# Attention preparation in a fused attention, mixture-of-experts and dense kernel: sign bits and k rows one tile later, two k-bit buffers, and a launch in other PSUM banks with VectorE constants

**Profile.** One profiled execution on the slowest core, in us unless ns is written; L12 is line 12 of the kernel. 1 busy time (PEld: TensorE's weight loads), 2 busy tenths in 40 slices (PEclk: granted clock), 3 DMA queues, 4 the chain that ended last, 5 costly groups with the idle time before them and its releaser, 6 DMA issues.

```text
span 978.1 us, 16497 instructions
## 1 busy us (share of the span) xinstructions
PE 925.1 (95%) x5082; PEld 758.2 (78%) x5083; DVE 429.4 (44%) x839; ACT 363.7 (37%) x790; POOL 506.7 (52%) x643
## 2 busy tenths in 40 slices
PE   4999999999999199999999999999899999999997
PEld 3787777777777188888888888887688878887886
DVE  3677787787775712632222222222444333332222
ACT  2577777777776112212222222222122222222221
POOL 5465677777781268988856565569891100000000
PEclk9999999999999589999999999999899999999999
DMA  7323124333101436787742424244431110001001
GB/s 193 119 49 75 42 62 105 106 71 96 42 17 45 149 103 230 230 312 235 237 170 86 171 86 172 86 172 157 155 110 44 44 43 23 22 1 44 1 1 43
DMA packets 101924, 101.41 MB, mean 104 GB/s; under 512 B 69664, under 2 KB 69664, under 8 KB 101344
## 3 DMA queue, kind: packets, MB, share of 16 engines
q1 hardware_dynamic: 90112, 72.74, 24.0%
q0 software_dynamic: 4400, 14.42, 4.8%
q10 hardware_dynamic: 7344, 13.37, 3.9%
HBM read 78.24 MB, written 22.28 MB: 103 GB/s over the span
## 4 chain that ended last, share of the span: by engine, by line
PE 68%; DVE 2%; ACT 1%; issue 1%; DMA 0%; ACTq 0%; POOL 0%; DVEq 0%; POOLq 0%
PE h_ps L1306 5%; PE h_ps L1308 5%; PE h_ps L1307 5%; PE y_ps L1353 5%; PE y_ps L1355 5%; PE y_ps L1354 5%; PE d_ps L1427 4%; PE d_ps L1429 4%; PE d_ps L1428 4%; PE g_ps L1404 4%; PE g_ps L1406 4%; PE g_ps L1405 4%; PE ht_ps L1338 2%; PE o_ps L1218 1%; PE xgt_ps L1296 1%; PE pt_ps L1208 1%
## 5 line engine op out<-in xcount | busy, mean ns | idle before, releaser
L575 POOL TENSOR_TENSOR w<-w_raw,w 128x1024 fp32r<-128x1024 f32 x72 | 172.8, 2400 | 6.0
L482 POOL TENSOR_SCALAR w<-w_raw 128x1024 fp32r<-128x1024 f32 (+1 forms) x88 | 87.4, 994 | 91.3 <-PE y_ps L1355 73.9
L1063 DVE TENSOR_TENSOR ht_lo<-ht_ps,ht_hi 128x512 fp32r<-128x512 f32 x56 | 36.1, 686 | 219.0 <-ACT ht_hi L810 219.0
L722 ACT ACTIVATE probs<-sc_ps,stats 128x768 f32<-128x768 f32 x96 | 95.3, 992 | 12.3 <-DVE stats L881 11.8
L879 DVE TENSOR_REDUCE one_max<-sc_ps 128x1 f32<-128x768 f32 x96 | 91.9, 957 | 12.2 <-PE sc_ps L1197 9.5
L1306 PE MATMUL h_ps<-w,xt_hi 128*128 x224 | 91.5, 408 | 0.1
L819 ACT ACTIVATE y_sb<-y_ps 128x512 f32<-128x512 f32 x28 | 16.7, 598 | 198.8 <-PE y_ps L1355 198.8
L1353 PE MATMUL y_ps<-w,ht_hi 128*128 x224 | 88.0, 393 | 2.2 <-DVE ht_lo L1063 2.2
L1308 PE MATMUL h_ps<-w,xt_lo 128*128 x224 | 88.6, 395 | 0.0
L1307 PE MATMUL h_ps<-w,xt_hi 128*128 x224 | 88.4, 395 | 0.0
L1355 PE MATMUL y_ps<-w,ht_lo 128*128 x224 | 88.0, 393 | 0.0
(11 more groups left out here) (193 smaller groups left out, 1805.1 us busy)
## 6 DMA issues: line engine op xcount, KB each, us to landing
w_raw<-in_moe_w SPq DMA_DIRECT2D x32, 1024.0 KB, 5.2
y_slots<-y_sb ACTq DMA_DIRECT2D x28, 256.0 KB, 2.0
x_slots<-x_sb SPq DMA_DIRECT2D x26, 256.0 KB, 2.8
k_in<-in_k SPq DMA_DIRECT2D x32, 192.0 KB, 3.0
q_in<-in_q SPq DMA_DIRECT2D x32, 192.0 KB, 3.3
xg<-x_slots ACTq DMA_DIRECT2D x23, 256.0 KB, 3.3
w_raw<-in_moe_w_in SPq DMA_DIRECT2D x4, 1024.0 KB, 4.7
w_raw<-in_moe_w_out SPq DMA_DIRECT2D x4, 1024.0 KB, 5.3
```

The lines of the kernel that those rows point to most:

```text
L575: G.tensor_tensor(lo, src, hi.bitcast(F32), ALU.subtract).then_inc(w_sem, 1)
```

**Starting point.**

| what | before |
|---|---|
| time, median of 3 (lowest to highest) | 979.75 us (974.79 to 979.99) |
| the profiled execution: time, span | 979.79 us, 978.1 us |
| TensorE busy over the span | 925.1 us (95%) |
| GpSimd, VectorE, ScalarE busy | 506.7, 429.4, 363.7 us |
| TensorE busy in 0 to 30 us | 15.28 us |
| TensorE busy in 110 to 210 and 210 to 310 us | 98.68 and 99.31 us |
| last matmul of attention begins | 316.5 us |
| the experts' first product begins | 342.5 us |

**Task.**

```python
batch, n_heads, seq, head_dim = (2, 8, 768, 64)          # proj is 64 x 6
q_bits = (np.einsum('bhsd,dk->bhsk', q, proj) > 0)
k_bits = (np.einsum('bhsd,dk->bhsk', k, proj) > 0)
mask = q_bucket[:, :, :, None] == k_bucket[:, :, None, :]
scores = np.where(mask, scale * np.matmul(q, k.transpose(0, 1, 3, 2)), -1e9)
attn = np.exp(scores - max); attn = attn / (sum + 1e-09)
x = np.matmul(attn, v)                                    # then the experts, then the dense layer
```

**Patch.** Sign bits and k rows: at step g, `bit_values` and `bits` now take tile g + 8 instead of g + 9, and `set_k_rows` takes g + 7 instead of g + 8. `kbits` has two buffers. `turn` waits for the bits of the tile three before it.

The launch: turned tiles go through the banks of `pt_ps` and `o_ps`, and projections alternate between `prep_ps` and a bank of `sc_ps`. The scores of steps 0 and 1 are made between the last launch tiles. VectorE fills nine constants that GpSimd filled; GpSimd makes the rest of the routing tables in the first four steps of the loop. TensorE starts after the identity matrix alone and waits for the projection only before its first use.

```diff
-            kbits = sb(a, "kbits", [P, PAIR])
+            kbits = sb(a, "kbits", [P, 2, PAIR])
...
+        def bits_at(s):
+
+            if isinstance(s, int) and s == 7:
+                return pt_ps[:, 1, 0:PAIR]
+            return sc_ps[:, 1, 1, 0:PAIR] if isinstance(s, int) and s < 9 and s % 2 else prep_ps[:, PAIR:]
+
+        def first_turn_at(s):
+
+            return o_ps[:, 0:PAIR] if s % 3 == 2 else pt_ps[:, s % 3, 0:PAIR]
...
-            G.memset(x_sb[:, TT - 1, :], 0.0).then_inc(zero_sem, 1)
...
+            pool.wait_ge(cleared, 9)
             pool.wait_ge(proj_in_sem, 32)
...
-                copy(k2[D:P, par, cols], kbits[D:P, :], PENALTY).then_inc(kfix_sem, 1)
+                copy(k2[D:P, par, cols], kbits[D:P, p % 2, :], PENALTY).then_inc(kfix_sem, 1)
...
-                    if not (last and r + 8 >= 12) and (r + 8) % 6 < 3:
-                        set_k_rows(g + 8, (r + 8) % 6, (r + 8) // 6 % 2, 2 * it + (r + 8) // 6)
+                    if not (last and r + 7 >= 12) and (r + 7) % 6 < 3:
+                        set_k_rows(g + 7, (r + 7) % 6, (r + 7) // 6 % 2, 2 * it + (r + 7) // 6)
+                    if first and r < 4:
+                        route_table((r + 2) % 4)
...
             for s in range(10):
-                raw_copy(s, s % 6, sc_ps[:, s // 2 % 2, s % 2, 0:PAIR])
+                raw_copy(s, s % 6, first_turn_at(s))
...
-                    after(dve, kfix_sem, 2 * (3 * h + p))
+                    after(dve, kfix_sem, 2 * (3 * h + p - (1 if p else 0)))
...
-            dve.wait_ge(consts_sem, 7)
-            dve.wait_ge(route_consts, 15)
+            for dst, value in ((x_sb[:, TT - 1, :], 0.0), (one_max[:], 1.0), (proj_st[:].bitcast(F32), 0.0), (turn_w[:, :, 0:D], 0.0),
+                               (lg[:], 0.0), (ones[:], 1.0), (tri[:], 1.0), (keep[:], 1.0), (ones_e[:], 1.0)):
+                V.memset(dst, value).then_inc(cleared, 1)
+            dve.wait_ge(cleared, 9)
+            dve.wait_ge(consts_sem, 6)
...
-                    if not (last and r + 9 >= 12):
-                        bits(g + 9, (r + 9) % 6, (r + 9) // 6 % 2, 2 * it + (r + 9) // 6)
+                    if not (last and r + 8 >= 12):
+                        bits(g + 8, (r + 8) % 6, (r + 8) // 6 % 2, 2 * it + (r + 8) // 6)
...
-                after(pe, raw_sem, s - 3)
+                after(pe, raw_sem, s - 2)
...
-                bits_read(s - 2, (p - 2) % 6, h if p >= 2 else h - 1)
+                bits_read(s - 3, (p - 3) % 6, h if p >= 3 else h - 1)
...
-                if isinstance(s, int) and (s < 9 or s == STEPS - 1):
+                if isinstance(s, int) and s < 8:
+                    bits_read(s - 2, (p - 2) % 6, h if p >= 2 else h - 1)
+                elif isinstance(s, int) and s >= STEPS - 2:
+                    pe.wait_ge(raw_sem, STEPS)
                     bits_read(s - 1, (p - 1) % 6, h if p else h - 1)
                 else:
-                    pe.wait_ge(raw_sem, s + 2)
+                    pe.wait_ge(raw_sem, s + 3)
...
             pe.wait_ge(ident_sem, 1)
-            pe.wait_ge(proj_sem, 4)
-            pe.wait_ge(route_consts, 15)
-            for s in range(12):
+            for s in range(11):
                 if s < 10:
                     first_turn(s, s % 6, s // 6)
+                if s == 3:
+                    pe.wait_ge(proj_sem, 4)
                 if s >= 3:
                     bit_values(s - 3, (s - 3) % 6, (s - 3) // 6, (s - 3) // 6)
+                if s == 7:
+                    scores(0, 0, 0)
+                if s == 9:
+                    bits_read(5, 5, 0)
+                    scores(1, 1, 0)
+            bits_read(7, 1, 1)
             pe.wait_ge(raw_sem, 10)
-            scores(0, 0, 0)
-            scores(1, 1, 0)
...
-                    if not (last and r + 9 >= 12):
-                        bit_values(g + 9, (r + 9) % 6, (r + 9) // 6 % 2, 2 * it + (r + 9) // 6)
+                    if not (last and r + 8 >= 12):
+                        bit_values(g + 8, (r + 8) % 6, (r + 8) // 6 % 2, 2 * it + (r + 8) // 6)
```

More of the change, by code:

```diff
@@ L241, in build @@
         scaled = sem("outputs_scaled")
-        zero_sem, zero_fill, route_in, route_consts = sem("zeros_made"), sem("pad_rows_zeroed"), sem("route_inputs"), sem("route_consts")
+        cleared, zero_fill, route_in, route_consts = sem("constants_cleared"), sem("pad_rows_zeroed"), sem("route_inputs"), sem("route_consts")
         softexp_sem, soft_sem, both_sem, rank_sem = sem("noise_exp"), sem("noise_scale"), sem("choices_made"), sem("ranks_made")
@@ L414, in _ @@
                 sp.dma_start(noise_sb[:], noise.rearrange("(t p) e -> p t e", p=P)).then_inc(route_in, 16)
-            sp.wait_ge(zero_sem, 1)
+            sp.wait_ge(cleared, 1)
             for t in range(2 * N // P, SLOT_TILES):
@@ L482, in copy @@
                 return G.tensor_scalar(dst, src, by, 1.0, ALU.mult, ALU.mult)
-            G.memset(x_sb[:, TT - 1, :], 0.0).then_inc(zero_sem, 1)
             G.memset(ident[:], 0.0).then_inc(consts_sem, 1)
             G.memset(q_off[:], 1.0).then_inc(consts_sem, 1)
-            G.memset(one_max[:], 1.0).then_inc(route_consts, 1)
             G.memset(k_off[:], 1.0).then_inc(consts_sem, 1)
-            G.memset(proj_st[:].bitcast(F32), 0.0).then_inc(consts_sem, 1)
-            pool.wait_ge(consts_sem, 4)
+            pool.wait_ge(consts_sem, 3)
             G.affine_select(out=ident[:], in_=ident[:], compare_op=ALU.not_equal, fill=1.0, base=0,
@@ L498, in _ @@
                             pattern=[[0, 1]], channel_multiplier=-1).then_inc(consts_sem, 1)
-            pool.wait_ge(consts_sem, 6)
+            pool.wait_ge(consts_sem, 5)
             G.affine_select(out=q_off[:], in_=q_off[:], compare_op=ALU.is_ge, fill=0.0, base=D + 2 * BITS - 1,
                             pattern=[[0, 1]], channel_multiplier=-1).then_inc(consts_sem, 1)
+            G.iota(iota_e[:], pattern=[[1, E]], base=0, channel_multiplier=0, allow_small_or_imprecise_dtypes=True).then_inc(route_consts, 1)
+            G.iota(iota_t[:], pattern=[[P, TT]], base=0, channel_multiplier=0, allow_small_or_imprecise_dtypes=True).then_inc(route_consts, 1)
+            G.iota(iota_s[:], pattern=[[1, SLOT_TILES]], base=0, channel_multiplier=0, allow_small_or_imprecise_dtypes=True).then_inc(route_consts, 1)
+            pool.wait_ge(cleared, 9)
             pool.wait_ge(proj_in_sem, 32)
             copy(proj_hi[:], proj_in[:]).then_inc(consts_sem, 1)
-            pool.wait_ge(consts_sem, 8)
+            pool.wait_ge(consts_sem, 7)
             for c in range(2):
@@ L510, in _ @@
                 pool.wait_ge(proj_sem, 2 * c + 2)
[L513 to L538, removed]
+            def route_table(i):
+                if i == 0:
+                    G.affine_select(out=tri[:], in_=tri[:], compare_op=ALU.is_gt, fill=0.0, base=0,
+                                    pattern=[[1, P]], channel_multiplier=-1).then_inc(route_consts, 1)
+                    pool.wait_ge(route_consts, 3)
+                    G.memset(iota_t[:, 0:1], -1.0).then_inc(route_consts, 1)
+                    G.memset(keep[:, :, 0:1], 0.0).then_inc(route_consts, 1)
+                elif i == 1:
+                    G.iota(lanes[:], pattern=[[1, P]], base=0, channel_multiplier=0, allow_small_or_imprecise_dtypes=True)
+                    G.iota(slot_tiles[:], pattern=[[1, SLOT_TILES]], base=0, channel_multiplier=0, allow_small_or_imprecise_dtypes=True)
+                    G.iota(token_ids[:].rearrange("p (c t) -> p c t", c=2), pattern=[[0, 2], [P, TT]], base=0, channel_multiplier=1,
+                           allow_small_or_imprecise_dtypes=True).then_inc(token_consts, 1)
+                else:
+                    half = i - 2
+                    if half:
+                        pool.wait_ge(route_consts, 4)
+                    G.affine_select(out=turn_w[:, :, 0:D], in_=turn_w[:, :, 0:D], compare_op=ALU.not_equal, fill=1.0, base=-half * D,
+                                    pattern=[[0, H], [-1, D]], channel_multiplier=1).then_inc(route_consts, 1)
@@ L606, in _ @@
                     set_k_rows(s - 2, s - 2, 0, 0)
+            set_k_rows(6, 0, 1, 1)
             pool.wait_ge(split_sem, 9)
-            set_k_rows(6, 0, 1, 1)
-            set_k_rows(7, 1, 1, 1)
             def body(it, first, last):
@@ L893, in bits @@
                 cols = slice(p % 3 * PAIR, (p % 3 + 1) * PAIR)
+                src = bits_at(s)
                 dve.wait_ge(bits_sem, s + 1)
                 if p >= 3:
-                    V.tensor_scalar(q2[D:P, par, cols], prep_ps[D:P, PAIR:], 0.0, q_off[D:P, 0:1], ALU.is_gt, ALU.subtract).then_inc(qbits_sem, 1)
+                    V.tensor_scalar(q2[D:P, par, cols], src[D:P], 0.0, q_off[D:P, 0:1], ALU.is_gt, ALU.subtract).then_inc(qbits_sem, 1)
                 else:
-                    after(dve, kfix_sem, 2 * (3 * h + p))
```

(33 more changed lines are left out.)

**Estimate beforehand.** The prediction took TensorE to bound the attention stage, its savings shifting everything behind it. 8 us in the launch plus 6 us in the loop made 14 us: 979.75 − 14, about 966 us, between 959 and 972.

**Outcome.** The edit saved 1.3% of the run time.

The kernel after takes 964.92 us, the median of 4 runs (964.02 to 967.91), against 979.76 us before (974.79 to 979.99). The ratio is 0.987, with a 95% interval of 0.984 to 0.990: 14.8 us less. The profiled execution took 964.12 us, with a span of 962.4 us.

A forecast was written before the change was run, and what follows sets the result against it.

The forecast's parts named there:

- 8 us in the launch: Launch: third scores, at 28.71 us before, should come near 20.7 us, 8 us gained.
- 6 us in the loop: Loop: 4.0 us of projection waits for GpSimd's split and some 2 us of turn waits go away.
- The first matmul can start near 5.5 us, 3.5 us earlier: Launch start: TensorE need not wait for GpSimd's last routing table, only for the first k rows; 3.5 us gained.
- Alternating banks shorten the interval of 1.44 us to some 1.2 us, 2 us in all: Launch tiles: projections no longer wait for VectorE's reading in the same bank; 2 us over eight tiles.
- Scores among the launch tiles start the softmax 2.5 us earlier: Launch: first scores made among the last tiles, instead of behind them, start the softmax chain some 2.5 us earlier.
- The split's waits of 4.0 us and some 2 us behind the single k-bit buffer go away, 6 us: Loop: one tile more of distance removes projections' split waits; turn waits above about 0.27 us each also go.
- What the change keeps: about 0.27 us of each turn: Loop turns: about 0.27 us of each wait, VectorE's reading of the previous step's bits, stays.
- GpSimd, late with the moved tables, could give it all back: First loop steps: late splits bring 4 us of softmax waits, about 980 us; chance 0.10 for within 0.5%.

**Why the prediction was right.**

The main cause of the 14.8 us is that sign bits and k rows are made one tile later. This half alone, on the kernel before, shortened the loop by 4.82 us (235.44 to 230.62 us) and brought the third scores, the first that wait for a softmax, 2.15 us earlier: 6.97 us together. (It took 968.6 us, 10.0 us below the runs of before in its series; 1.8 us of this lie in the first loop steps, in which TensorE's clock rose sooner.) The early start is the second cause: undoing it in the kernel after moved the third scores back by 3.48 us and the time up to 968.4 us. Putting all launch projections back into one bank cost 1.55 us from the first matmul to the third scores, and putting the scores back behind the tiles 0.64 us, each in a kernel whose clock also moved at another time. These pieces, measured on different kernels, add up to 12.6 us; the profiles of before and after show 7.85 us in the launch and 4.8 us in the loop, 12.7 us. The prediction gave 966 us from 8 us in the launch and 6 us in the loop.

- *The first matmul can start near 5.5 us, 3.5 us earlier* (from 9.20 us that would be 3.7 us). Right: 6.03 us, 3.17 us earlier, released by the k rows. Nothing behind it hid the delay: with the constants as before, the first matmul was 3.18 us later and the third scores 3.48 us.
- *Alternating banks shorten the interval of 1.44 us to some 1.2 us, 2 us in all.* Right in kind and nearly in size. From the first projection to the eighth the mean interval fell from 1.48 to 1.25 us. With all launch projections in one bank, the interval of 1.44 us came back and the third scores came 1.55 us later, counted from the first matmul; TensorE then also stayed longer at the lower clock, and the run does not separate the two. What limits after is GpSimd: 1.56 us per tile where it also sets k rows. The Trainium skill, PSUM — Partial Sum Buffer, "Summary: rules for kernel authors", advises a different bank where PSUM is read while a matmul runs. No run here tests that rule: with one bank this kernel waits until VectorE has read, and 1.44 us against 0.85 us between the first two projections is the price of that wait.
- *Scores among the launch tiles start the softmax 2.5 us earlier.* This step failed. With both scores behind the last tile, the third scores came only 0.64 us later, measured from the first matmul, and some of that was a lower clock. Early scores waited: ready by 15.0 us, they were looked at by VectorE at 17.92 us, because its program takes them up behind the last launch tile's low part. What filled the place of this term, 2.15 us, came from the lag, which the prediction saw only in the loop: the ninth tile's projection, which had waited 1.48 us for its k bits, left the launch.
- *The split's waits of 4.0 us and some 2 us behind the single k-bit buffer go away, 6 us.* Right in kind, too large by a quarter, and wrong in what did it. The loop gained 4.8 us. Five of the 18 waits for the split that were counted, 1.9 us, stand unchanged in the kernel after, as gaps behind an output product; the other 13, 2.1 us, are gone, and so are the 2.0 us that five turns waited above 0.27 us. And the second buffer added nothing: with one buffer and the lag, the loop took 230.67 us against 230.63 us. The lag alone ended VectorE's waits for GpSimd, 10.0 us in 10 cases before and none after.
- *What the change keeps: about 0.27 us of each turn.* Right. In the kernel after, the 47 waits of turns come to 12.3 us, and none is longer than 0.3 us.
- *GpSimd, late with the moved tables, could give it all back.* It did not: the loop of the kernel with tables ahead of the launch is 230.60 us, against 230.63 us with tables in the first steps.

The sum came out closer than its terms, 14.8 us for a forecast of 14, and that is luck: the launch and the loop give 12.7 us, and two things outside the sum made up the rest. The first loop steps, from the third scores to the second output product, were 0.8 us shorter, and in the profiled executions the experts took 2.4 us less. The first products show a part of that: before, 11 of them ran in 0.63 us or more, after, 7; the others take 0.39 to 0.47 us. In the first 10 us of that stage the clock was granted at 0.75 before and 0.83 after, in the rest of it at 0.99 and 1.00. No instruction of that stage was changed. In the eight profiled executions of this study, with the same instructions there, it took between 346.9 and 349.2 us; before had the longest and after the shortest. So this part of the gain varies with the execution and is not shown to belong to the change. The runs of before by themselves lie between 974 and 980 us.

**What to carry to other kernels.**

Where one engine waits for the next in a ring of buffers, try one step more of distance before a second buffer: here the distance took away the waits for the split and for the buffer together, and the buffer added nothing to it (the buffer without the distance was not run). Look also at what a longer distance takes out of the launch, since work that moves into the loop no longer stands ahead of the first result. A result that is made early is worth only what its first reader makes of it: see when the reader gets to it.

**What the runs showed of the hardware that was not expected.**

TensorE's clock in the first 40 us moves times by as much as the edits do. From the third scores to the second output product, the kernel before took 15.76 us and the same kernel with the early start alone 12.60 us, with the same instructions in the same order on TensorE; the scores took 1.62 us in the one and 0.93 us in the other. In that launch, which started earlier, the rise came before the third scores; in the kernel after, the clock rose between 10.4 and 11.9 us, and was granted at 0.52 from 21.6 to 28.0 us after TensorE had idled 3.15 us. The clock also fell without so long an idle: with the first scores behind the launch tiles, the same form of projection that had taken 0.39 us at 13.22 us took 0.58 us at 14.79 us, after two waits of 0.84 us. The Trainium skill, TensorE: Matmul & The Clock Gate, "Part 1: The HAM clock gate", says that the array runs at half its clock until activity releases it, and that the moment of release varies from run to run. The two levels agree with the trace (granted at 0.52 from 21.6 to 28.0 us, at 1.00 from 29 to 32 us). Each kernel has one trace here, so a varying moment of release is not shown directly. What the runs do show is that the kernel before, unchanged, ran 13 times at a mean granted clock of 0.981, in 976.9 to 980.2 us, and six times at 0.984 or 0.985, in 974.0 to 976.2 us. A gain of a few us between two kernels is therefore best compared among runs of like clock, or by stage.
